# Dropping the warming products and holding back early weight loads in an attention and two-MLP kernel

**Trace summary.** How to read it: one execution, slowest core, us unless ns; L and a number is a source line. 1 busy time by engine, 2 the same in 40 slices (tenths; PEclk the granted TensorE clock), 3 DMA queues, 4 the chain that set the end, 5 groups by cost and what they waited for, 6 DMA issues and landing times.

```text
span 872.5 us, 15859 instructions
## 1 busy us (share of the span) xinstructions
PE 855.7 (98%) x5993; PEld 804.0 (92%) x5993; DVE 582.5 (67%) x794; ACT 437.7 (50%) x1052; POOL 386.2 (44%) x375
## 2 busy tenths in 40 slices
PE   9899999999989999999999999999999999999998
PEld 6799989999989999999999989988889998998996
DVE  7582989899989999983204476768644448544444
ACT  5596745744555445445656444436533237333332
POOL 5596979956897454525732000204211317112120
PEclk9799999999999999999999999999999999999999
DMA  9871253312432211002103341101501011310013
GB/s 289 242 279 46 73 171 114 106 56 76 152 112 96 74 73 68 7 2 100 38 28 97 98 136 32 42 25 49 169 25 48 25 49 32 91 49 25 25 49 72
DMA packets 34252, 72.80 MB, mean 83 GB/s; under 512 B 3616, under 2 KB 14496, under 8 KB 34176
## 3 DMA queue, kind: packets, MB, share of 16 engines
q1 hardware_dynamic: 32000, 69.17, 24.9%
q10 hardware_dynamic: 2176, 2.62, 1.1%
HBM read 62.34 MB, written 9.44 MB: 82 GB/s over the span
## 4 chain that ended last, share of the span: by engine, by line
PE 86%; POOL 6%; DVE 3%; issue 2%; ACT 1%; DMA 1%; POOLq 0%; ACTq 0%
PE acc L2195 20%; PE hid L2167 19%; PE hid L2232 19%; PE acc L2249 14%; PE pa L2249 7%; POOL gl L1276 2%; POOL own L1238 2%; DMA own<-in_vc_dram 1%; POOL apart L1251 1%; PE acc L1997 1%; PE pa L2109 1%; PE pa L2128 1%; DVE x2l L1647 1%; PE pa L2096 1%; POOL vd L1244 1%
## 5 line engine op out<-in xcount | busy, mean ns | idle before, releaser
L1276 POOL TENSOR_TENSOR gl<-relu,gh 128x288 fp32r<-128x288 f32 x128 | 141.3, 1106 | 138.9 <-PE acc L2195 95.8
L2195 PE MATMUL acc<-gh,wbh 128*128 128x288 f32 (+1 forms) x512 | 154.1, 301 | 0.0
L2167 PE MATMUL hid<-xh,wah 128*128 128x288 f32 x512 | 152.4, 299 | 0.0
L2195 PE MATMUL acc<-gl,wbh 128*128 128x288 f32 (+1 forms) x512 | 151.5, 296 | 0.0
L2195 PE MATMUL acc<-gh,wbl 128*128 128x288 f32 (+1 forms) x512 | 151.2, 295 | 0.0
L2167 PE MATMUL hid<-xh,wal 128*128 128x288 f32 x512 | 150.4, 295 | 0.0
L2167 PE MATMUL hid<-xl,wah 128*128 128x288 f32 x484 | 142.0, 294 | 0.0
L1878 ACT ACTIVATE relu<-hid 128x288 f32<-128x288 f32 x128 | 52.3, 408 | 140.5 <-PE hid L2167 109.4
L2232 PE MATMUL hid<-x2h,wqh 128*128 128x384 f32 x336 | 113.2, 337 | 2.4 <-DVE odd L1683 2.4
L2232 PE MATMUL hid<-x2h,wql 128*128 128x384 f32 x336 | 113.2, 337 | 0.0
L2232 PE MATMUL hid<-x2l,wqh 128*128 128x384 f32 x336 | 112.8, 336 | 0.0
(11 more groups left out here) (202 smaller groups left out, 1781.4 us busy)
## 6 DMA issues: line engine op xcount, KB each, us to landing
w2b_raw<-in_w2b_dram SPq DMA_DIRECT2D x24, 512.0 KB, 3.2
kl<-in_kw_dram SPq DMA_DIRECT2D x6, 960.0 KB, 6.5
vl<-in_vw_dram SPq DMA_DIRECT2D x6, 960.0 KB, 4.7
x2T<-ystage SPq DMA_DIRECT2D x8, 576.0 KB, 3.4
own<-in_vc_dram SPq DMA_DIRECT2D x24, 160.0 KB, 2.2
x2raw<-x2T SPq DMA_DIRECT2D x10, 384.0 KB, 3.8
out_dram<-ostage SPq DMA_DIRECT2D x30, 128.0 KB, 2.4
own<-in_kc_dram SPq DMA_DIRECT2D x12, 288.0 KB, 3.0
```

Of the source, the lines that this page charges most:

```text
L1276: g.tensor_tensor(out=gl[:, turn % LRING1, 0:NS], in0=relu[:, f % 2, :], in1=gh[:, turn % GRING1, 0:NS].bitcast(F32), op=ALU.subtract).the ...
L2167: one = pe.matmul(dst, w[:, f, d, :], x[:, j % XRING, d, :], start=i == 0, stop=i == 3 * KT - 1)
L2195: one = pe.matmul(acc[:, d, n], w[:, f, cols], g[:, turn % ring, n], start=(f == 0 and p == 0), stop=(f == FT - 1 and p == 2))
```

**Timings so far.**

| | before |
|---|---|
| measured time, median (lowest to highest) | 875.48 us (875.4 to 876.12) |
| the profiled execution: its own time, its span | 874.29 us, 872.5 us |
| TensorE matmul busy | 855.7 us (98%) |
| weight load / VectorE / ScalarE / GpSimd busy | 804.0 / 582.5 / 437.7 / 386.2 us |
| TensorE busy from 0 to 100 us of the span | 94.36 us |
| TensorE's waits, longest first | 3.7 us in `acc<-dpT,band` (nothing named), 2.7 us for ScalarE `pc`, 2.4 us in two pieces for VectorE `odd` |

**Task.**

```python
def _attn_ref(q, k, v):                       # (4, 8, 576, 64) each
    # heads of four positions averaged, 144 x 144 attention, repeated four times
    out_up = np.repeat(sm_attn(q_d, k_d, v_d), 4, axis=2)
    mask = np.abs(pos[:, None] - pos[None, :]) < 4
    scores = np.where(mask, scale * q @ k.T, -1e9)
    out_local = softmax(scores) @ v           # a band of 7 keys
    return out_up + out_local

x = attention output as (2304, 512)
h = x @ w_in;  r = max(h, 0);  x = (s * r * r + b) @ w_out      # d_ff 2048
h = x @ w_in2; out = (h - tanh(h)) @ w_out2                     # d_ff 2048
```

**Patch.** The diff removes the products with the identity. Of the weights, only the first two loads of `w1a` are issued at once; `w1a` from block 2, the first two loads of `w1b` and `q1` wait for the first `dense_values`. The stage loads of the second batch wait for the last `dense_values`, and its first sum is planned after `hidden1` 0, 8. The diff is whole but for unchanged lines.

```diff
--- before.py
+++ after.py
@@ -86,7 +86,6 @@
 HIGHS = 1
 LATE_HIGH = 14
 
-SPARE = 0.75
 SEEN = {"load_k0": 1.8, "load_q0": 1.8, "load_values0": 1.8, "load_band0": 1.8, "load_stage": 1.8, "load_w1a": 1.8,
         "load_w1b": 1.8, "load_band1": 1.8, "load_q1": 1.8, "load_fours": 1.8}
 LOADS_A = [(0, 1), (1, 2), (2, 4), (4, 8), (8, 12), (12, 16)]
@@ -315,6 +314,8 @@
             after = [("value_groups", i) for i in range(2)] if half and f0 >= 2 * WGROUP else [("dense_values", FOURS - 1)] if half and f0 >= WGROUP else []
             if not half and f0 >= WGROUP:
                 after = [("dense_values", FOURS - 1)]
+            elif f0 < WGROUP and (half or f0 > 1):
+                after = [("dense_values", 0)]
             o.add("SP", 0.5, (2, f0 + 3 * half), (("load_w1a", "load_w1b")[half], i), after, kbytes=256 * (f1 - f0))
     for f, half in sorted(itertools.product(range(FT), range(2)), key=lambda one: turn_of(*one)):
         turn = turn_of(f, half)
@@ -345,7 +346,7 @@
               [("load_values0", half), ("load_values1", half)] + ([] if half in VALUES_POOL else [("dense_norm", FOURS - 1)]))
     o.add("SP", 0.5, (0, 1, 2), ("load_band0",), kbytes=650)
     o.add("ACT", 0.45, (0, NPAIR + 2), ("load_band0_odd",), kbytes=520)
-    o.add("SP", 0.5, (2, 3), ("load_q1",), kbytes=393)
+    o.add("SP", 0.5, (2, 2.5), ("load_q1",), [("dense_values", 0)], kbytes=393)
     o.add("SP", 0.5, (2, 4), ("load_band1",), [("dense_values", FOURS - 1)], kbytes=650)
     o.add("ACT", 0.45, (-2, 0), ("load_band1_odd",), [("x_high", 0, KT - 1)], kbytes=520)
     o.add("POOL", 5.0, (0, 1), ("dense_mask",), [("identity",)])
@@ -392,12 +393,14 @@
         for n in range(NLOAD if b else 0):
             user = stage_slots()[b, n][2]
             o.add("SP", 0.6, (2, 6, n) if b == 1 else (0 if n < 8 else 1, b, 1, n), ("load_stage", b, n),
-                  ([("group_sums", *user)] if user is not None else []) + ([("hidden1", 2 * b - 3, 0)] if b > 1 and n == 0 else []), kbytes=300 if n < 8 else 150)
+                  ([("group_sums", *user)] if user is not None else []) + ([("hidden1", 2 * b - 3, 0)] if b > 1 and n == 0 else [("dense_values", FOURS - 1)] if b == 1 else []), kbytes=300 if n < 8 else 150)
             after = [("load_stage", b, n)]
             if n < 8:
                 after.append(("scores", *last_use(b - 1, n // 2)))
             else:
                 after.append(("weigh", *last_use(b - 1, (n - 8) // 2)))
+            if (b, n) == (1, 0):
+                after.append(("hidden1", 0, 8))
             o.add("POOL", (1.9, 2.6)[n % 2] if n < 8 else 1.6, (1, b, n), ("group_sums", b, n), after)
         for i in range(steps(b)):
             hp, n = pair_of(b, i), len(thirds_of(b, i))
@@ -866,13 +869,6 @@
 
 
 
-    spare, over_at = {}, o.end["identity",]
-    for step in o.order["PE"][:o.order["PE"].index(("hidden1", 0, 0)) + 1]:
-        cost = o.tasks[step][1]
-        began = o.begin[step]
-        spare[step] = int((began - over_at) * SPARE / 0.11)
-        over_at = began + cost
-
     def bank(kind, *key):
 
         m = o.fill[(kind, *key)]
@@ -1042,6 +1038,7 @@
                              band[u, 0, 0:EVEN[0], :, :].rearrange("c p n -> p c n")).then_inc(s_band[u], 16)
 
             elif kind == "load_q1":
+                sp.wait_ge(s_dout, 1)
                 sp.dma_start(qT0[:, :, NOW_Q:SEQ], q1.rearrange("a p n -> p a n")).then_inc(s_q1, 16)
 
             elif kind == "load_queries":
@@ -1078,8 +1075,8 @@
             elif kind == "load_w1a":
                 i, = key
                 f0, f1 = LOADS_A[i]
-                if f0 >= WGROUP:
-                    sp.wait_ge(s_dout, FOURS)
+                if f0 > 1:
+                    sp.wait_ge(s_dout, FOURS if f0 >= WGROUP else 1)
                 sp.dma_start(wa_raw[:, f0:f1, :, :].rearrange("p f k n -> p f (k n)"), w1a[f0:f1, :, :].rearrange("f p n -> p f n")
                              ).then_inc(s_wa[i], 16)
 
@@ -1089,8 +1086,8 @@
                 if f0 >= 2 * WGROUP:
                     sp.wait_ge(s_vsum[0], 4)
                     sp.wait_ge(s_vsum[1], 4)
-                elif f0 >= WGROUP:
-                    sp.wait_ge(s_dout, FOURS)
+                else:
+                    sp.wait_ge(s_dout, FOURS if f0 >= WGROUP else 1)
                 sp.dma_start(wb_raw[:, f0:f1, :], w1b[f0:f1, :, :].rearrange("f p n -> p f n")).then_inc(s_wb[i], 16)
 
             elif kind == "load_w2a":
@@ -1992,12 +1989,6 @@
 
         pe.wait_ge(s_ident, 2)
         for kind, *key in o.order["PE"]:
-            turns, rest = divmod(spare.get((kind, *key), 0), 4)
-            for i in range(turns):
-                pe.matmul(acc[:, 3, 2 * P:4 * P], ident[:, :], over(ident[:, :], [[0, 2], [1, P]]), start=True, stop=True)
-            for i in range(rest):
-                pe.transpose(acc[:, 3, 3 * P:4 * P], ident[:, :], ident[:, :])
-
             if kind == "dense_scores":
                 a, = key
                 for hp in (2 * a, 2 * a + 1):
```

**Predicted.** Bound by a latency chain (block values, additions, high part of x, first hidden product), then by TensorE's stream start and clock. Sum: -3.7 - 1.3 - 0.4 + 2 + 1 = -2.4 us, or 873.1 us, range 870.9 to 876.6.

**Outcome.** The edit cost 1.2% of the run time.

The changed kernel takes 886.20 us (882.28 to 888.15 in four runs) against 875.44 us before (874.89 to 876.12): a ratio of 1.0117, 95% interval 1.0081 to 1.0153. It is slower by 10.8 us, where 873.1 us was forecast. The profiled execution is the fastest of the four, 882.28 us with a span of 880.5 us, so its trace shows 6.8 us of the loss against 875.44 us, and 8.0 us against the profiled execution of before (spans of 880.5 and 872.5 us); the other three (885.51 to 888.15 us) lost more, and have no trace.

A forecast was written before the change was run, and what follows sets the result against it.

The forecast's parts named there:

- the sums of the second batch give GpSimd back to the weight low parts: On GpSimd: the second batch's sums leave it free for the weight low parts, so delayed weights arrive in time; no size.
- the stop goes: TensorE's 3.68 us stop in the block-value products, read as instructions late behind early loads, goes: -3.7 us.
- The strongest way to the other side: Stop not from the loads, or only moved elsewhere in TensorE's stream; cold clock costs 3 us: about 876.8 us; slower 0.24.
- the warming products are worth about 3 us of clock against 1.7 us of waits: Without them, waits before first hidden product (-1.3 us) and last weighing (-0.4 us) go; cold clock costs 2 + 1 us.
- The first of its terms: First hidden products run cold: about 4 us of the stream at half speed lose about 2 us.
- The early part of the sum: Ahead of the first hidden products: stop -3.7 us, waits -1.3 and -0.4 us, slower transposes and scores +1 us.

**Why the prediction was wrong.**

**The main cause: the stage sums of the second batch were put off.** The condition that the first of these sums is planned after the ninth hidden block costs 8.1 us: with everything else of the change and the warming products the kernel took 880.1 us, and 872.0 us with the condition taken out. Without warming products the same pair is 886.2 and 877.4 us, 8.8 us. On the kernel before the condition alone costs 3.8 us (879.2 against 875.4 us). It costs because it moves GpSimd's work, not because it adds any. `vd` is what GpSimd adds up of the values of the second batch, and `gl` the low part that it makes of each finished hidden block. The first `vd` starts 15.5 us later in the changed kernel (116.24 against 100.75 us; 114.77 against 98.86 us in the pair with warming products), and TensorE, which has the hidden products of the first tiles to fill the time until then, comes to the steps of the second batch with the sums not made. In the changed kernel it waits 3.8 us for `vd` at 117 us, and 2.8 us in two pieces for `gl` behind 180 us. In the pair with warming products the waits of TensorE from 80 to 300 us sum up to 11.2 us with the condition and to 2.9 us without it: 8.3 us, about the whole of the 8.1 us. Behind the long wait the granted clock is low as well: 0.66 from 120 to 130 us in the changed kernel, 1.00 before.

A further cost was looked for in VectorE, which was busy for only 1.15 us from 70 to 80 us before. One `gl` of 288 elements takes 2.94 us beside a VectorE product of 2.67 us, while three of them take 802 ns on average from 70 to 80 us in the kernel before, where VectorE is nearly idle. Over the stretch of 80 to 130 us the group of these subtractions (operation, count, busy us and mean ns, idle before) reads, before:

```profile
L1276 POOL TENSOR_TENSOR gl<-relu,gh 128x288 fp32r<-128x288 f32 x11 | 11.8, 1073 | 3.9 <-PE acc L2195 3.9
```

After:

```profile
L1273 POOL TENSOR_TENSOR gl<-relu,gh 128x288 fp32r<-128x288 f32 x11 | 15.1, 1377 | 3.0 <-ACT relu L1881 2.8
```

Eleven subtractions take 15.1 us instead of 11.8 us. The condition has little part in that: between the two kernels with warming products that differ by it alone, the mean is 1328 ns with it and 1241 ns without it in that stretch, and from 40 to 200 us it is 1091 and 1118 ns. The Trainium skill, page "SBUF — State Buffer", section "SBUF: two separate sides", says that VectorE and GpSimd share one port pair by an exclusive lock, which a VectorE operation in a two-port mode or with two inputs in SBUF wants too, and that the one which comes second blocks until the other's instruction is over. The 0.80 us with VectorE nearly idle and the 2.94 us beside one long product of two inputs agree with it: this `gl` ends 0.67 us behind the product. Not every overlap costs, since the `gl` at 117.13 us after takes 0.78 us while a VectorE operation of 1.38 us runs; the runs don't show why.

**The step "the sums of the second batch give GpSimd back to the weight low parts" failed.** It was one clause without a number, and stood in the sum at nothing; it cost 8.1 to 8.8 us of the 13.1 us between the forecast 873.1 us and the measured 886.2 us. GpSimd did get time back, and didn't use it: in the trace after, it idles 7.8 us before `gl` waiting for ScalarE's `relu` between 40 and 200 us, 0.8 us before; in the pair with warming products it is 8.6 us with the condition and 0.9 us without. The prediction asked what the delayed work frees, not when its result is needed.

**The step "the stop goes" was half right, and left out why it stood where it did.** The stop of 3.68 us in the block values comes from loads that fill the DMA engines: with only the loads held back (warming products kept, condition out) it shrinks to 0.69 us, with 345 matmuls ahead in both traces, and the DMA share there is 0.23 instead of 1.07. But such a stop hangs on the position in TensorE's stream. The warming products are 43 matmuls of that stream, and without them the next place where it can stop, 469 matmuls in, lies in the third hidden block, while the weights fill the DMA engines. There the stop is 3.57 us on the kernel before without warming products, and 4.52 us in the slowest run with the loads held back and neither warming products nor condition, in both cases with a clock of 0.50 to 0.68 behind it.

That the stop is instructions coming late, as the prediction read it, can be seen in the packets of the DMA queues that the traces keep. The page of every run has this row (queue, kind: packets, MB, share):

```profile
q8 instruction: 48, 0.79, 0.4%
```

| kernel | matmuls ahead | the stop | packet, start to landing | landing to end of stop |
|---|---|---|---|---|
| before | 345 | 22.98 to 26.66 | 24.17 to 25.22 | 1.44 |
| before, with the condition | 345 | 22.88 to 26.54 | 23.99 to 25.05 | 1.49 |
| before, no warming products | 470 | 36.32 to 39.89 | 37.12 to 38.32 | 1.57 |
| loads held back, no warming products, no condition | 469 | 39.04 to 43.56 | 40.69 to 41.98 | 1.58 |
| the same, 43 products at the start | 220 | 17.54 to 19.30 | 16.56 to 17.79 | 1.51 |
| before, no warming products (its earlier, short stop) | 345 | 25.64 to 26.33 | 23.85 to 24.95 | 1.38 |
| loads held back, warming products, no condition | 345 | 23.37 to 24.06 | 21.71 to 22.67 | 1.39 |
| the changed kernel with warming products | 345 | 22.86 to 23.32 | 20.71 to 21.91 | 1.41 |
| the changed kernel | 469 | 35.55 to 36.19 | 33.30 to 34.85 | 1.34 |

Every one of these stops, long or short, ends 1.34 to 1.58 us after a packet has landed. In the four long ones the packet starts only 0.8 to 1.7 us after TensorE has stopped, with the DMA share between 1.05 and 1.07; the packet itself takes 1.05 to 1.29 us, so what is late is its start. In the five kernels with the 43 products the place 469 matmuls in lies ahead of the third hidden block, and its packet had landed 2.3 to 9.1 us before TensorE came there. The other short stop of the changed kernel, 0.69 us at 27.2 us ahead of a weighing, is not of this kind: it stays with its step (358 matmuls in, and 401 with 43 products at the start), and no packet of q8 landed in the 4.8 us before it.

The strongest way to the other side in the prediction named this move, and came to 876.8 us. The change without the condition took 877.4 us, close to that: even there the forecast gain of 2.4 us is a loss of 2.0 us. The condition's 8.8 us stand on top.

**The step "the warming products are worth about 3 us of clock against 1.7 us of waits" left out the largest term.** It nets to a loss of 1.3 us. Taking them out costs 4.8 us on the kernel before, 5.4 us with the loads held back, and 6.1 us with the loads held back and the condition. The first of its terms was about right where it can be read: 24 hidden products take 4.88 instead of 3.39 us in the changed kernel, 1.5 us where about 2 us was forecast. (The clock fell to 0.50 within the stop of the kernel before, at 23.8 us, and not behind it, as the prediction has it.) But the cold clock around the first hidden products isn't what costs the 5 us: with the 43 products all at the start of TensorE's stream, where it has nothing else to do, the kernel takes 872.5 us against 872.0 us with them in their places and 877.4 us without any, and its granted clock is 0.50 from 25 to 30 us and 0.61 from 30 to 35 us, colder than with them (0.50 and 0.85). And the slowest run without any, 881.9 us, had a granted clock of 1.00 from 15 to 40 us, up to its stop of 4.52 us. What they did was to set the place of the stop. A cold clock does belong to the price of a stop within the hidden products: on the kernel before without warming products it was 0.50 from 39.0 to 45.8 us, right behind the stop, and the lead of 3.45 us at the first `relu<-hid` had become 0.55 us behind at the third and 3.07 us behind at the 16th. The Trainium skill, page "Runtime: NRT & Kernel Launch", section "Instruction fetch mechanics", says that each engine's sequencer fetches its instructions through a DMA queue of its own, block by block, while it executes; the packets of 16 KB in the table agree with that. It also calls the cost mostly hidden: here it was 3.57 to 4.52 us where the DMA engines were full, and 0.69 us with a DMA share of 0.23.

**What held.** The early part of the sum was about right: the first `relu<-hid` starts 4.03 us earlier in the changed kernel's trace, and with the loads held back alone the kernel is 3.5 us faster, where 3.7 us was forecast for the stop. In steps the change goes from 875.4 us to 872.0 (loads held back), 880.1 (condition added) and 886.2 us (warming products taken out). That the last two hardly depend on their order is measured too: the condition costs 8.1 us with warming products and 8.8 us without, taking these out costs 5.4 us without the condition and 6.1 us with it.

**What stays open.** The gain of the held-back loads doesn't simply carry through: the first `relu<-hid` is 2.83 us ahead, the 40th only 0.07 us, and the end 2.6 us, since a wait of 2.7 us for ScalarE's `pc` near 250 us is gone. Why the condition costs 3.8 us on the kernel before and 8 us with the loads held back isn't settled; the planned order differs in more than the sums. Why a packet starts late in one run and in time in another isn't settled either: with the loads held back and 469 matmuls ahead it started 1.65 us after TensorE had stopped, and in the changed kernel 2.25 us before. So the trace of the changed kernel shows only 0.64 us of stop in the third hidden block. That its three slower runs had the long one is likely, by the spread of 871.0 to 881.9 us in the kernel that differs by the condition alone, and not shown.

**What to carry to other kernels.**

Work that is taken out of the way at one place is done at another: before a task is put off, look up when its result is needed. In a planned order one precedence can move a whole chain; here it cost 8.1 us, where the loads held back gained 3.5 us. And where a kernel keeps filler instructions, test them moved as well as removed: the same number at an idle place tells whether they work by what they do or by where they put the instructions behind them.

**What the runs showed of the hardware that was not expected.**

43 matmuls more, whether among the first steps or all at the start, kept the third of these places out of the hidden products; five runs then agreed within 1.6 us, and ten runs without them spread over 10.9 us.
- A GpSimd subtraction of 128x288 took 0.80 us with VectorE nearly idle and 2.94 us beside a VectorE product of 2.67 us.
- A granted clock of 0.50 and 0.61 from 25 to 35 us instead of 0.50 and 0.85, around the first hidden products, went with a difference of 0.5 us in the whole.
